# Sorted rows, one block and 64-row tiles on two column groups for the experts of a fused kernel

## The diff under test

The feed-forward scatters whole rows, with row number and gate weight behind them, to their expert's place in `x_sorted`, and `x_rows` and `lists` go. Feed-forward and experts share one block. After the last scatter ScalarE stores a strip of 64 empty rows behind each expert's rows. Tiles have 64 rows, loaded by a plain transfer one tile ahead, and a second time with their number and weight for the result. In both products the rows are the stationary side and the weights move; two matmuls at a time go to two groups of 64 columns of the array. The hidden rows are turned before the second product, whose two halves VectorE adds in two operations. An expert's `w1` is no longer held back for its first tile, its `w2` until the tile's rows have landed.

```diff
-    x_rows = nc.dram_tensor("x_rows", (N, DM), F32).ap()
-    lists = nc.dram_tensor("lists", (E * N, 2), I32).ap()
+    x_sorted = nc.dram_tensor("x_sorted", (E * (N + ROUND), DM + 2), F32).ap()   # ROUND = 64
...
             def store_rows(n):
                 sp.wait_ge(s["rows_copied"], TILES * (n + 1))
-                for to in (x_rows, out):
-                    sp.dma_start(to[bass.ds(n * T, T), :].rearrange("(t p) d -> p t d", p=P), y[:])\
-                      .then_inc(s["rows_stored"], 16)
+                sp.dma_start(out[bass.ds(n * T, T), :].rearrange("(t p) d -> p t d", p=P), y[:, :, 0:DM])\
+                  .then_inc(s["rows_stored"], 16)
...
+            def load_weights(e):
+                slot = e % SLOTS
+                sp.wait_ge(c["result_ready"], entry(sp, TILES_UNTIL, e) + 1)
...
+                for half in range(2):
+                    cols = slice(half * (EF // 2), (half + 1) * (EF // 2))
+                    sp.dma_start(w1_sb[slot][:, :, cols], w1[e].rearrange("(k p) f -> p k f", p=P)[:, :, cols])\
+                      .then_inc(w1_loaded[slot][half], 16)
+                sp.wait_ge(c["x_loaded"], 16 * (entry(sp, FIRST_TILE, e) + 1))
...
+                for half in range(2):
+                    chunks = slice(half * (EF // 2 // P), (half + 1) * (EF // 2 // P))
+                    sp.dma_start(w2_sb[slot][:, chunks, :], w2[e].rearrange("(f p) d -> p f d", p=P)[:, chunks, :])\
+                      .then_inc(w2_loaded[slot][half], 16)
...
+            def sort(n):
                 pool.wait_ge(s["slots_ready"], n + 1)
                 for t in range(TILES):
                     nc.gpsimd.indirect_dma_start(
-                        out=lists, out_offset=bass.IndirectOffsetOnAxis(ap=slot[:, t:t + 1], axis=0),
-                        in_=record[:, t, :], in_offset=None, bounds_check=E * N - 1, oob_is_err=False)\
-                        .then_inc(s["listed"], 16)
+                        out=x_sorted, out_offset=bass.IndirectOffsetOnAxis(ap=slot[:, t:t + 1], axis=0),
+                        in_=y[:, t, :], in_offset=None, bounds_check=E * EACH - 1, oob_is_err=False)\
+                        .then_inc(s["sorted"], 16)
...
+            def store_tile(g):
+                pool.wait_ge(c["result_ready"], g + 2)
...
+                nc.gpsimd.indirect_dma_start(
+                    out=out, out_offset=bass.IndirectOffsetOnAxis(ap=result_to[:, 0:1], axis=0),
+                    in_=result[:], in_offset=None, bounds_check=N - 1, oob_is_err=False)\
+                    .then_inc(c["result_stored"], 16)
+                pool.wait_ge(c["result_stored"], 16 * (g + 1))
+                pool.sem_inc(c["result_free"], 1)
...
+            def turn_x(g):
+                pe.wait_ge(c["x_loaded"], 16 * (g + 1))
...
+                for k in range(K):
+                    last = nc.tensor.transpose(x_ps[:, k * ROUND:(k + 1) * ROUND], x[:, k * P:k * P + P],
+                                               ident[0:ROUND, 0:ROUND])
+                last.then_inc(c["x_turned"], 1)
+
+            def tile(g, e, loads):
+                slot = e % SLOTS
+                pe.wait_ge(c["xT_ready"], g + 1)
+                for half in range(2):
+                    pe.wait_ge(w1_loaded[slot][half], 16 * loads)
...
+                    for k in range(K):
+                        for group in range(2):
+                            at = half * (EF // 2) + group * (EF // 4)
+                            last = nc.tensor.matmul(hidden_ps[group * ROUND:(group + 1) * ROUND, half, 0:EF // 4],
+                                                    xT[:, k, :], w1_sb[slot][:, k, at:at + EF // 4],
+                                                    start=(k == 0), stop=(k == K - 1))
+                    last.then_inc(c["hidden_ready"], 1)
+                turn_x(g + 1)
+                for half in range(2):
+                    pe.wait_ge(c["h_ready"], 2 * g + half + 1)
...
+                    for i in range(2):
+                        last = nc.tensor.transpose(hT_ps[:, half, i * P:(i + 1) * P], h[:, half, i * P:(i + 1) * P], ident[:])
+                    last.then_inc(c["h_turned"], 1)
+                pe.wait_ge(c["result_ready"], g + 1)
+                for half in range(2):
+                    pe.wait_ge(w2_loaded[slot][half], 16 * loads)
+                    pe.wait_ge(c["hT_ready"], 2 * g + half + 1)
...
+                    for i in range(2):
+                        for group in range(2):
+                            last = nc.tensor.matmul(out_ps[group * ROUND:(group + 1) * ROUND, :],
+                                                    hT[:, half, i, group * ROUND:(group + 1) * ROUND],
+                                                    w2_sb[slot][:, 4 * half + 2 * group + i, :],
+                                                    start=(half == 0 and i == 0), stop=(half == 1 and i == 1))
+                last.then_inc(c["out_ready"], 1)
...
+            act.wait_ge(s["tally_ready"], 2)
+            for e in range(E):
+                nc.scalar.dma_start(x_sorted[bass.ds(entry(act, FIRST_FREE, e, E * EACH - ROUND), ROUND), :], empty[:])\
+                    .then_inc(s["closed"], 16)
+
+            def load_x(g):
+                first = act.value_load(tiles[0:1, bass.ds(FIRST_ROW * E + g, 1)], min_val=0, max_val=E * EACH - ROUND)
+                nc.scalar.dma_start(x[:], x_sorted[bass.ds(first, ROUND), 0:DM]).then_inc(c["x_loaded"], 16)
+
+            def tile(g):
+                act.wait_ge(c["x_turned"], g + 2)
...
+                nc.scalar.copy(xT[:], x_ps[:, 0:K * ROUND].rearrange("p (k t) -> p k t", k=K)).then_inc(c["xT_ready"], 1)
+                load_x(g + 1)
+                for half in range(2):
+                    act.wait_ge(c["hidden_ready"], 2 * g + half + 1)
...
+                    nc.scalar.activation(h[:, half, :], hidden_ps[:, half, 0:EF // 4], ACT.Relu).then_inc(c["h_ready"], 1)
+                act.wait_ge(c["result_ready"], g + 1)
...
+                nc.scalar.dma_start(kept[:], x_sorted[bass.ds(first, ROUND), :]).then_inc(c["kept_loaded"], 16)
+
+            act.wait_ge(s["sorted"], 16 * TILES * BLOCKS)
+            act.wait_ge(s["closed"], 16 * E)
+            load_x(0)
...
+            def tile(g):                                      # VectorE
+                for half in range(2):
+                    dve.wait_ge(c["h_turned"], 2 * g + half + 1)
...
+                    nc.vector.tensor_copy(hT[:, half, :, :], hT_ps[:, half, 0:2 * P].rearrange("p (i t) -> p i t", i=2))\
+                        .then_inc(c["hT_ready"], 1)
+                dve.wait_ge(c["kept_loaded"], 16 * (g + 1))
+                dve.wait_ge(c["result_free"], g + 1)
+                dve.wait_ge(c["out_ready"], g + 1)
...
+                nc.vector.tensor_copy(result_to[:], kept[:, DM:DM + 1].bitcast(I32))
+                nc.vector.scalar_tensor_tensor(part[:], out_ps[0:ROUND, :], kept[:, DM + 1:DM + 2], kept[:, 0:DM],
+                                               ALU.mult, ALU.add).then_inc(c["part_ready"], 1)
+                dve.wait_ge(c["part_ready"], g + 1)
...
+                nc.vector.scalar_tensor_tensor(result[:], out_ps[ROUND:2 * ROUND, :], kept[:, DM + 1:DM + 2], part[:],
+                                               ALU.mult, ALU.add).then_inc(c["result_ready"], 1)
```

More of the change, by code:

```diff
@@ L30 @@
 NOWHERE = 1 << 20
+ROUND = 64
 def need(engine, sem, count):
@@ L93, in build @@
         ident = sb(whole, "ident", [P, P])
-        tiles = sb(whole, "tiles", [1, 4 * E], I32)
+        tiles = sb(whole, "tiles", [1, 5 * E + N // ROUND + E + 2], I32)
         with ExitStack() as feed:
@@ L579, in _, with rest @@
                     copy_probs(p - 1, "p4end")
-def feed_forward(nc, x_heads, x_rows, out, lists, ident, win, wout, x_raw, router, tiles,
-                 x_stored, PAIRS, sem, sb, ps, sizes):
-    N, DM, FF, E = sizes
+def rest(nc, x_heads, x_sorted, out, w1, w2, ident, win, wout, x_raw, router, tiles,
+         x_stored, PAIRS, feed, sem, sb, ps, sizes):
+    N, DM, FF, E, EF = sizes
     K, F = DM // P, FF // P
@@ L596, in feed_forward @@
     with own:
-        y = sb(own, "y", [P, TILES, DM])
+        y = sb(own, "y", [P, TILES, DM + 2])
         x_high = sb(own, "x_high", [P, 2 * K, T], F32R)
@@ L646, in feed_forward @@
                  "rows_copied", "rows_stored", "y_turned", "yT_copied", "logits_ready", "shifted_ready",
-                 "exps_ready", "chosen_ready", "ranks_ready", "slots_ready", "listed", "lists_cleared",
-                 "constants_ready", "vector_steps", "constant_steps", "waited")
+                 "exps_ready", "chosen_ready", "ranks_ready", "slots_ready", "sorted",
+                 "tally_ready", "closed", "constants_ready", "vector_steps", "constant_steps", "waited")
         s = {n: sem("b_" + n) for n in names}
-        block = own.enter_context(nc.Block())
+    feed.close()
@@ new lines, in rest, with entry, all_tiles @@
+    late = ExitStack()
+    with late:
```

(124 more changed lines are left out.)

191 lines of the change are left out of this document (28 added, 163 removed).

## The computation

```python
# q, k, v: (4, 8, 576, 64); x: 2304 rows of 512 (batch x position, heads side by side)
attn = softmax(mask(q @ k.T / 8)) @ v          # mask: block of 64 of the query >= that of the key
h = x @ w_in                                   # 512 -> 2048
x = (max(h, 0) + log1p(exp(-|h|))) @ w_out     # 2048 -> 512
out = x.copy()
do_compute = x @ w_skip > 0                    # rows that go to an expert at all
xc = x[do_compute]
logits = xc @ w_gate                           # 8 experts
e_idx = argmax(logits)
gate_w = softmax(logits)[e_idx]
for e in range(8):
    mask = e_idx == e
    if not mask.any(): continue
    h = max(xc[mask] @ w1[e], 0)               # 512 -> 1024
    y[mask] = gate_w[mask] * (h @ w2[e])       # 1024 -> 512
out[do_compute] = xc + y
```

## Baseline

| | |
|---|---|
| device time, median of 3 (lowest, highest) | 764.74 us (763.23, 765.02) |
| the profiled execution: its own time, and the span of its trace | 762.43 us, 760.8 us |
| PE busy | 700.2 us (92%) |
| DVE, ACT, POOL busy | 421.1, 398.6, 166.2 us |
| software DMA queue (indirect transfers, list loads) | 1,616 packets, 1.34 MB |
| expert weights moved | 6 transfers of 1,024 KB, 3 of 2,048 KB |
| granted TensorE clock, mean of the run | 0.976 |
| granted TensorE clock, 640 to 660, 660 to 676, 676 to 690, 690 to 755 us | 0.74, 0.50, 0.84, 1.00 |

### One profiled run, no edit

How to read it: one execution, slowest core, us unless ns; L and a number is a source line. 1 busy time by engine, 2 the same in 40 slices (tenths; PEclk the granted TensorE clock), 3 DMA queues, 4 the chain that set the end, 5 groups by cost and what they waited for, 6 DMA issues and landing times. The chain is left out here.

```text
span 760.8 us, 12800 instructions
## 1 busy us (share of the span) xinstructions
PE 700.2 (92%) x4056; PEld 559.1 (73%) x4057; DVE 421.1 (55%) x1001; ACT 398.6 (52%) x973; POOL 166.2 (22%) x224
## 2 busy tenths in 40 slices
PE   5899999999889999999999999999999999149996
PEld 3565556556478999988998898899889988146664
DVE  3676666666366676566557656865676564301010
ACT  2667676766555566556655655565656555001010
POOL 2867667676400000010001000100010001111110
PEclk9999999999999999999999999999999999569999
DMA  7454755552110003000300030021002000262552
GB/s 180 110 159 136 180 150 136 156 144 76 56 57 1 1 0 125 1 1 0 124 0 0 14 110 0 0 75 49 0 0 83 0 0 10 92 217 81 177 166 77
DMA packets 80347, 56.04 MB, mean 74 GB/s; under 512 B 60910, under 2 KB 64110, under 8 KB 80304
## 3 DMA queue, kind: packets, MB, share of 16 engines
q1 hardware_dynamic: 78688, 54.18, 24.0%
q0 software_dynamic: 1616, 1.34, 0.6%
HBM read 41.18 MB, written 15.89 MB: 75 GB/s over the span
## 5 line engine op out<-in xcount | busy, mean ns | idle before, releaser
L723 PE MATMUL hidden<-x_high,w_in_high 128*128 (+1 forms) x384 | 133.0, 346 | 9.5 <-DVEq L896 5.5
L804 ACT ACTIVATE mag<-hidden 128x384 f32<-128x384 f32 x96 | 47.3, 493 | 163.3 <-PE hidden L725 163.3
L724 PE MATMUL hidden<-x_low,w_in_high 128*128 (+1 forms) x384 | 130.3, 339 | 0.0
L725 PE MATMUL hidden<-x_high,w_in_low 128*128 (+1 forms) x384 | 130.3, 339 | 0.0
L736 PE MATMUL rows_out<-w_out_high,g_high 128*128 128x512 f32 x288 | 114.0, 396 | 0.4 <-DVE g_low L903 0.4
L738 PE MATMUL rows_out<-w_out_high,g_low 128*128 128x512 f32 x288 | 114.0, 396 | 0.0
L737 PE MATMUL rows_out<-w_out_low,g_high 128*128 128x512 f32 x288 | 113.3, 393 | 0.0
L699 POOL DMA_INDIRECT lists<-record,slot x18 | 19.0, 1053 | 427.9 <-DVE slot L944 296.7
L723 PEld LDWEIGHTS hidden<-x_high,w_in_high 128*128 128x128 f32 x384 | 72.7, 189 | 14.7 <-DVEq L896 7.9
L430 ACT ACTIVATE probs<-scores,neg_max 128x128 f32<-128x128 f32 (+3 forms) x128 | 67.2, 531 | 25.0 <-DVE neg_max L505 20.3
L260 POOL TENSOR_SCALAR probs<-probs,inverse 128x128 f32<-128x128 f32 (+3 forms) x128 | 65.9, 536 | 52.6 <-DVE inverse L526 52.6
(11 more groups left out here) (136 smaller groups left out, 1098.8 us busy)
## 6 DMA issues: line engine op xcount, KB each, us to landing
w<-in_moe_w_dram SPq DMA_DIRECT2D x6, 1024.0 KB, 5.1
w<-in_moe_w_dram SPq DMA_DIRECT2D x3, 2048.0 KB, 8.5
x_heads<-x_pair SPq DMA_DIRECT2D x16, 288.0 KB, 2.1
x_raw<-x_heads SPq DMA_DIRECT2D x6, 768.0 KB, 7.4
x_rows<-y SPq DMA_DIRECT2D x6, 768.0 KB, 3.6
out_dram<-y SPq DMA_DIRECT2D x6, 768.0 KB, 6.0
q_nat<-in_q_dram SPq DMA_DIRECT2D x32, 128.0 KB, 2.5
k_nat<-in_k_dram SPq DMA_DIRECT2D x32, 128.0 KB, 2.5
```

The source lines that it names most:

```text
L723: nc.tensor.matmul(o, win["high"][:, k, cols], high, start=(k == 0), stop=False)
L724: nc.tensor.matmul(o, win["high"][:, k, cols], low, start=False, stop=False)
L725: last = nc.tensor.matmul(o, win["low"][:, k, cols], high, start=False, stop=(k == K - 1))
```

## Forecast, written ahead of the run

TensorE was taken to bound the expert stage once it runs. The sum was 764.7 - 12 (tiles) - 6.5 (earlier first product) + 3 = 749 us, with 739 to 762 us in 8 of 10 cases.

## Measured

The kernel now needs 1.6% less time.

The changed kernel takes 751.87 us (median of 4, 750.53 to 753.57) against 763.99 us: ratio 0.9842, 95% interval 0.9822 to 0.9862, or 12.1 us less.

A forecast was written before the change was run, and what follows sets the result against it.

The forecast's parts named there:

- The tiles: Expert stage: seven tiles of 64 rows at about 9.3 us each, 65 us in all, 12 us less than before.
- seven tiles, from the packets of the software queue: Expert stage: 1.34 MB in 1,616 packets fits some 325 chosen rows, which makes seven tiles of 64.
- The hand-over: Before the first product: one transfer and a block boundary fewer, first product near 670.5 us, 6.5 us earlier.
- eight closing stores and one load: ScalarE at the hand-over: eight closing stores, then one load, put at 4.8 us, as the list load took under weight traffic.
- The weights: First second-layer weights: issued only when x has landed, they take 8.5 us, so 2 to 3 us of waiting.
- The scatter's loop: Tile results: the scatter's 5.7 us landing plus result work makes a loop of 7.7 us, just under the tile.
- The end: End of the kernel: the result takes two VectorE operations, 0.8 us more.

## Review

### Why the prediction was right, and where it was only right by its sum

**The outcome and its cause.** The change made the kernel 12.1 us faster (763.99 to 751.87 us), against a forecast of 749 in a range of 739 to 762. The main cause is that seven tiles of 64 rows took 65.6 us where five of 128 rows had taken 77.6, and the two column groups of TensorE are what makes a tile of half the rows cost little more than half, 8.70 against 15.4 us. With both groups' matmuls put on the same 64 columns, a product took 7.07 instead of 3.65 us, a tile 15.55 instead of 8.70, and the kernel 796.5 us; with the groups kept apart and only issued in turn it took 757.5. The Trainium skill, "TensorEngine Tiling (Array Packing)", section "Key Properties", says that different tiles of the array can load weights and multiply in parallel; these traces agree.

The groups alone don't make the gain. A row of a full tile costs more than before, 8.70 us for 64 against 15.4 for 128; what is saved is empty rows, since seven tiles of 64 hold 448 rows and five of 128 hold 640. An estimate from the same two times: had every old tile been full, ten new ones would take 87 us against 77, a loss.

**The tiles: right, by 12 us forecast and 12.0 measured, with errors that cancel.** The steady tile was forecast at 9.3 us and took 8.70. The first took 11.2: TensorE had idled at the lower clock (granted 0.50) while it waited for x, the clock was still 0.50 when the first product began, that product took 5.37 us, and the second tile's rows were waited for. The third took 0.6 more, for table reads, and the fourth 1.4 more, for its x. That there would be seven tiles, from the packets of the software queue, held: the trace shows seven scatters.

**The hand-over: wrong, the step that failed.** The forecast had the first product 6.5 us sooner, because one of two transfers in a row (a list load and a gather) and a block's boundary went. It came 1.6 us later. The term of "eight closing stores and one load", put at 4.8 us, was mis-sized: from the first store's issue to x's landing it took 15.1 us. ScalarE issued the eight stores in 9.7 us, each with a read of a table, the load could go only 2.7 us after the last, and it took 2.6. Another 1.8 us, in no term of the forecast, went to TensorE reading its tables after x had come. Without the stores (all memory cleared ahead) the time from the last scatter's issue to the first product fell from 21.7 to 12.6 us, though that kernel lost more elsewhere; with the tables read first the gap of 1.8 us went. Issuing all stores sooner gained 2.0 us there and nothing that the medians show.

**Why the sum came out all the same.** The hand-over was 8 us off its forecast. Against that 2 to 3 us of waiting for weights did not come, and 3 us of the gain lie outside the pair of traces compared. That this leaves a miss of only 3 us is luck; the tiles are what the forecast had right.

**Why fixing one of these alone returned so little.** Small loads slow down beside weights. The first x load landed in 2.6 us with no weights on the way and in 7.0 us beside 2 MB of them (closing stores split between two queues, so that it went out earlier); tables read first gained 1.3 us at the hand-over and lost 2.6 in the tiles (1.8 of it in longer stalls for x, and 1.7 in a product at a lower clock, less 0.9 won back); x loaded sooner only moved the stall to the kept rows, and the kernel took 755.1 us. With the weight traffic cut to an eighth, the slowest x load from 690 us on took 3.4 us instead of 7.8, and the fourth tile's stall was gone. The Trainium skill, "Trainium Kernel Development and Optimization", section "Key Constraints", says that the queues of SyncE, ScalarE and GpSimd share the same 16 DMA engines and interleave; what it costs a small load, 2.5 against up to 7.8 us, is this case's number.

**The weights: overestimated.** 2 to 3 us of waiting for second-layer weights were forecast and none came: issued at 675.8 us, they were there when the second product began at 686.45, 10.7 us later, after a first product that was itself 1.7 us longer than a steady one. First-layer weights issued early, which the forecast gave no value, were worth 3.3 us: held back until x had landed, the kernel took 755.1 us.

**The scatter's loop: not a limit.** It was put at 7.7 us on a landing of 5.7; the scatters of 64 rows landed in 2.6.

**The end:** 0.8 us longer was forecast, 1.5 measured.

**What stays open.** 3 us of the 12.1 aren't in the pair of spans compared: the profiled execution before was 1.6 us below its median, that after 1.7 us above. Part of the gain may lie in the feed-forward, where a store of 768 KB per block went. From its first to its last first-layer product it took 423.5 us in the one profile before and 420.5 to 422.1 in eleven profiles with the change and no early clearing; no run put that store back, so this cause isn't shown, and the forecast of no effect there wasn't tested. Whether 64-row tiles would also pay with the weights as the stationary side wasn't tried. That the first product is long because of the clock alone isn't shown either: the trace has the clock at 0.50 as it begins, and the one attempt to raise it ended too early.

### What to carry to other kernels

Where groups leave their last tile largely empty, halve the tile, put the rows on the stationary side and run two column groups: half the rows at little more than half the time, 8.70 against 15.4 us. It pays only while it saves empty rows, seven tiles for five here; at ten for five it would not. And count what stands between the stages one store at a time: eight small stores behind one another, each with its table read, took back all that the dropped transfer and block boundary had saved. When weights stream, a small load on which everything waits belongs ahead of them; ordering the transfers by need, with the stores on two queues and the tables read first, took this kernel from 751.9 to 746.7 us (3.8 us less, each set against the kernel before measured beside it).

### What was not expected of the hardware

- Two column groups overlapped even when issued four records of one group at a time (second product 3.68 against 3.65 us), and partly with eight in a row (4.65 us; 7.07 on one group).
- Short stalls between products were sometimes followed by a lower clock and sometimes not. Behind a stall of 1.81 us for x (tables read first) the granted clock was 0.70 over 4 us, and behind one of 1.15 us (memory cleared ahead) it was 0.57; in both a product took 5.35 us instead of 3.65. Behind stalls of 1.34 us (the changed kernel) and 2.19 us (x copied and loaded sooner) it stayed at 1.00. What decides it these runs don't show.
